# Angle sums by a triangular product, the carry by DMA, end magnitudes in the state step

### What is the reference?

```python
scale = np.minimum(mag, 0.999) / (mag + 1e-06)      # mag = |a|
for t in range(S):
    new_re = ar * S_re - ai * S_im                  # a = scale * (a_re + i a_im)
    new_im = ar * S_im + ai * S_re
    S_re, S_im = (new_re + k_t v_t^T, new_im)
    y[:, :, t] = q_t . S_re
h = x @ w_in;  g = maximum(0.01 * h, h);  x = g @ w_out
h = x @ w_in;  g = where(h > 0, h, exp(min(h, 0)) - 1);  out = g @ w_out
```

### What does the change do?

For the first four chunks the angle was already summed by a product with the triangular matrix `causal` in fp32. For the others it was transposed to channels in rows, scanned from a carry, reduced modulo a turn, and transposed back. Now it is split in a high and a low fp32r half, in turns instead of radians, and summed by two products with a triangular fp32r matrix. The carry is the last row of the batch's phases before: it is stored to DRAM and loaded spread over 128 rows, and VectorE adds it. The reduction takes two passes after that. The end magnitude, which was a small product into the angle's bank, becomes products into columns 48 to 55 of the state's bank, in the state step; the last four chunks, which carry no state on, no longer compute it. All slots of the attention's steps are set anew.

```diff
+            def store_turn(m):
+                sp.wait_ge(phase_ready, m + 1)
+                sp.dma_start(carries[m % B:m % B + 1, :], turn_of(m)[P - 1:P, :]).then_inc(carry_out[m % B], 16)
+
+            def load_before(m):
+                sp.wait_ge(carry_out[m % B], 16 * (m // B))
+                if m > B:
+                    sp.wait_ge(sum_read, m - B)
+                sp.dma_start(before[:], carries[m % B:m % B + 1, :].broadcast_to([P, E])).then_inc(in_before, 16)
...
+            def angles_hi(m):
+                act.wait_ge(angle_ready, m + 1)
+                sc.activation(angs[:, m % 2, 0], ang[:], ACT.Copy, scale=1.0 / TURN).then_inc(angle_hi, 1)
...
+            def angles_lo(m):
+                dve.wait_ge(angle_hi, m - B + 1)
+                vec.scalar_tensor_tensor(angs[:, m % 2, 1], ang[:], 1.0 / TURN, angs[:, m % 2, 0].bitcast(F32), ALU.mult,
+                                         ALU.subtract).then_inc(angle_lo, 1)
...
             def phases(m):
...
-                    for p in range(KC):
-                        ins = vec.tensor_tensor_scan(x[:, p], ang_bank(m)[:, p * P:(p + 1) * P], ones[:],
-                                                     carry[:, m % B, p], ALU.add, ALU.mult)
-                    ins.then_inc(scan_ready, 1)
-                    dve.wait_ge(scan_ready, m - B + 1)
...
-                step(vec.tensor_scalar(y, x, 1.0 / TURN, ROUND, ALU.mult, ALU.add))
-                step(vec.tensor_scalar(y, y, ROUND, -TURN, ALU.subtract, ALU.mult))
-                vec.tensor_tensor(y, x, y, ALU.add).then_inc(phase_ready, 1)
+                    dve.wait_ge(in_before, 16 * (m - B + 1))
+                    vec.tensor_tensor(ang[:], x, before[:], ALU.add).then_inc(sum_read, 1)
+                    dve.wait_ge(sum_read, m - B + 1)
+                    turn_free(m)
+                    step(vec.tensor_scalar(y, ang[:], -1.0, ROUND, ALU.mult, ALU.add))
+                    vec.scalar_tensor_tensor(y, y, ROUND, ang[:], ALU.subtract, ALU.add).then_inc(phase_ready, 1)
...
             def angles_across(m):
...
-                for p in range(KC):
-                    ins = tr(ang_bank(m)[:, p * P:(p + 1) * P], ang_of(m)[:, p * P:(p + 1) * P], ident[:])
-                ins.then_inc(angle_t, 1)
+                pe.wait_ge(summed_ready, 1)
+                pe.wait_ge(angle_lo, m - B + 1)
+                mm(o, summed[:], angs[:, m % 2, 0], start=True, stop=False)
+                mm(o, summed[:], angs[:, m % 2, 1], start=False, stop=True).then_inc(angle_t, 1)
...
-            def phase_back(m):
...
             def state_step(m):
...
+                pe.wait_ge(endmag_ready, m + 1)
+                for g in range(D2 // DA):
+                    ins = mm(sum_bank(m)[DA * g:DA * (g + 1), D:D + H],
+                             pick[:].rearrange("d a e -> d (a e)")[:, DA * g:DA * (g + 1)],
+                             endmag[:, m % 2].rearrange("d r p -> d (r p)"), start=True, stop=True)
                 ins.then_inc(state_made, 1)
```

Of the slots, four of SyncE and VectorE, as examples:

```diff
-                for m in chunks_at(a, -540, (-173, -173, -155, -131, 1, 87, 112, 294)):
+                for m in chunks_at(a, -481, (-173, -171, -167, -110, -108, 89, 99, 356)):
                     load_gates(m)
...
+                for m in chunks_at(a, -72, (-100122, -100122, -100122, -100122, 19, 97, 358, 368)):
+                    if not first(m):
+                        load_before(m)
+                for m in chunks_at(a, 103, (-110, -109, 17, 89, 98, 358, 604, 607)):
+                    if not end(m):
+                        store_turn(m)
...
-                for m in chunks_at(a, 545, (-307, -291, -204, -109, 92, 402, 712, 1122)):
+                for m in chunks_at(a, 537, (-308, -292, -202, -108, 48, 431, 750, 1122)):
                     phases(m)
```

More of the change, by code:

```diff
@@ L23, with fused @@
 SLOPE = 0.01
-def fused(nc, sem, q, k, v, a_re, a_im, weights, out, hidden, weak, attention, mlps):
+def fused(nc, sem, q, k, v, a_re, a_im, weights, out, hidden, carries, weak, attention, mlps):
     B, H, S, D = q.shape
@@ L87, in fused @@
         res = sb("res", [P, TB * E])
+        with nc.sbuf_tensor("angs", [P, 2, 2, E], F32R) as angs:
+            pass
         gate = sb("gate", [P, 2, 2, E])
@@ L95, in fused @@
         decay = sb("decay", [D2, HP, P])
-        phase, turn = (sb(n, [P, KC, P]) for n in ("phase", "turn"))
+        turn, before = sb("turn", [P, E]), sb("before", [P, E])
         rot = sb("rot", [P, 2, H, 2, D])
@@ L102, in fused @@
         member, parted = sb("member", [D2, 2, HP]), sb("parted", [D2, 2, HP])
-        carry = sb("carry", [P, B, KC, 1])
         magd = sb("magd", [D2, 2, 2, HP])
-        ident, causal, ones = sb("ident", [P, P]), sb("causal", [P, P]), sb("ones", [P, P])
+        ident, causal, ones = sb("ident", [P, P]), sb("causal", [P, P]), sb("ones", [P, 1])
+        summed = sb("summed", [P, P], F32R)
         pick = sb("pick", [D2, 2, D])
@@ L180, in fused @@
         sine_step, sine_ready = sem("sine_step"), sem("sine_ready")
-        turned, carried, carried_first = sem("turned"), sem("carried"), sem("carried_first")
+        turned, in_before = sem("turned"), sem("in_before")
+        carry_out = [sem(f"carry_out{b}") for b in range(B)]
         cols_made, q_out, k_out = sem("cols_made"), sem("q_out"), sem("k_out")
@@ L458, in sines_of @@
                 functions(TRIGS)
[L459 to L464, removed]
+                act.wait_ge(phase_ready, m + 1)
                 act.wait_ge(scaled, m + 1)
-                sc.activation(x, turn, ACT.Sin, scale=0.5).then_inc(sine_step, 1)
-                sc.activation(roots_of(m), turn, ACT.Sin)
+                sc.activation(x, turn_of(m), ACT.Sin, scale=TURN / 2).then_inc(sine_step, 1)
+                sc.activation(roots_of(m), turn_of(m), ACT.Sin, scale=TURN)
                 act.wait_ge(sine_step, m + 1)
@@ L497, in _ @@
                     split_x(*x)
-                for m in chunks_at(a, 240, (-490, -365, -245, -215, -104, 67, 329, 569)):
+                for m in chunks_at(a, 272, (-491, -491, -486, -217, -129, 116, 372, 567)):
                     inverse(m)
-                for m in chunks_at(a, 643, (-230, -224, -160, -9, 266, 621, 905, 1332)):
+                for m in chunks_at(a, 659, (-219, -218, -129, -9, 246, 568, 1012, 1270)):
                     sines_of(m)
-                for m in chunks_at(a, 375, (-323, -322, -234, -179, -16, 170, 542, 826)):
+                for m in chunks_at(a, 384, (-491, -491, -232, -216, -74, 181, 526, 842)):
                     gate_logs(m)
-                for m in chunks_at(a, 592, (-234, -233, -186, -34, 205, 525, 763, 1207)):
+                for m in chunks_at(a, 612, (-234, -234, -214, -73, 181, 525, 842, 1204)):
                     decay_roots(m)
@@ L512, in _ @@
                     split_g(n)
-                for n in weights_at(a, 0, (-321, -229, -215, -185, -155, -37, 15, 71, 201, 207, 341, 447, 517, 580, 723, 742)):
+                for n in weights_at(a, 0, (-491, -233, -215, -131, -127, -77, -8, -7, 182, 243, 373, 438, 564, 565, 697, 820)):
                     split_w(n)
-                for m in chunks_at(a, 826, (-210, -185, -96, 115, 398, 729, 1080, 1348)):
+                for m in chunks_at(a, 860, (-216, -130, -103, 116, 372, 758, 1121, 1392)):
                     channels_out(m, 0)
-                for m in chunks_at(a, 425, (-307, -299, -230, -125, 14, 286, 705, 901)):
+                for m in chunks_at(a, 426, (-488, -487, -218, -128, -11, 182, 695, 843)):
                     angles(m)
-                for m in chunks_at(a, 511, (-280, -236, -208, -33, 123, 375, 830, 1090)):
-                    end_roots(m)
-                for m in chunks_at(a, 863, (-195, -183, -65, 157, 484, 735, 1140, 1419)):
+                for m in chunks_at(a, 475, (-100122, -100122, -100122, -100122, -10, 246, 696, 885)):
+                    if not first(m):
+                        angles_hi(m)
+                for m in chunks_at(a, 600, (-487, -231, -130, -103, 248, 438, 820, 1140)):
+                    if not end(m):
+                        end_roots(m)
+                for m in chunks_at(a, 883, (-215, -130, -76, 116, 435, 758, 1206, 1398)):
                     channels_out(m, 1)
@@ L524, in _ @@
                     from_h(n)
-                for m in chunks_at(a, 1013, (-142, -114, -4, 315, 679, 889, 1322, 1566)):
+                for m in chunks_at(a, 995, (-128, -105, -10, 244, 564, 890, 1317, 1529)):
                     chunk_to_x(m)
-                for m in chunks_at(a, 294, (-429, -350, -247, -210, -101, 51, 397, 728)):
+                for m in chunks_at(a, 248, (-429, -350, -485, -218, -104, 52, 438, 630)):
                     if m >= 2:
@@ L611, in tangents @@
                 dve.wait_ge(inv_ready, m + 1)
-                if used(m):
+                if m > B:
+                    dve.wait_ge(phase_ready, m)
+                elif used(m):
                     dve.wait_ge(angle_t, used(m))
@@ L628, in decays @@
```

(106 more changed lines are left out.)

54 lines of the change are left out of this document (22 added, 32 removed).

### What does the profiler show before the change?

How to read it: one execution, slowest core, us unless ns; L and a number is a source line. 1 busy time by engine, 2 the same in 40 slices (tenths; PEclk the granted TensorE clock), 3 DMA queues, 4 the chain that set the end, 5 groups by cost and what they waited for, 6 DMA issues and landing times.

```text
span 1040.1 us, 19276 instructions
## 1 busy us (share of the span) xinstructions
PE 999.0 (96%) x7566; PEld 896.6 (86%) x7566; DVE 674.2 (65%) x1361; ACT 575.9 (55%) x1089; POOL 3.5 (0%) x22
## 2 busy tenths in 40 slices
PE   1789999999999999999999999999999999999998
PEld 1678999988888888888888999999999999999997
DVE  7998988887778777777744476545444444444443
ACT  8987877777777777667652365333333233332322
POOL 1000000000000000000000000000000000000000
PEclk8899999999999999999999999999999999999999
DMA  7554332422222232223100244001010010010000
GB/s 151 103 125 103 70 55 46 79 39 39 62 39 40 39 70 41 45 40 84 39 1 1 91 129 138 1 1 62 1 61 1 1 61 1 23 39 1 31 1 34
DMA packets 163762, 51.65 MB, mean 50 GB/s; under 512 B 139217, under 2 KB 159825, under 8 KB 163665
## 3 DMA queue, kind: packets, MB, share of 16 engines
q1 hardware_dynamic: 163664, 50.35, 21.6%
HBM read 40.89 MB, written 9.44 MB: 48 GB/s over the span
## 4 chain that ended last, share of the span: by engine, by line
PE 90%; DVE 7%; issue 1%; ACT 1%; DMA 0%; SPq 0%; DVEq 0%; ACTq 0%
PE ph L867 37%; PE acc L887 33%; PE even L887 5%; PE even L949 2%; PE odd L949 2%; PE even L957 2%; PE odd L957 2%; PE even L979 1%; PE odd L1006 1%; PE chain L899 1%; PE even L988 1%; PE even L983 1%; PE even L992 1%; DVE qk L681 1%; PE chain L919 1%
## 5 line engine op out<-in xcount | busy, mean ns | idle before, releaser
L373 ACT CAST g_hi<-gf 128x512 fp32r<-128x512 f32 (+2 forms) x208 | 122.4, 588 | 217.1 <-PE even L887 128.9
L867 PE MATMUL ph<-x_hi,w_lo 128*128 128x512 f32 (+2 forms) x624 | 235.3, 377 | 0.0
L867 PE MATMUL ph<-x_lo,w_hi 128*128 128x512 f32 (+2 forms) x624 | 234.9, 376 | 0.0
L867 PE MATMUL ph<-x_hi,w_hi 128*128 128x512 f32 (+2 forms) x624 | 233.9, 375 | 0.0
L365 ACT ACTIVATE gx<-ph 128x512 f32<-128x512 f32 (+2 forms) x208 | 117.7, 566 | 158.2 <-PE ph L867 157.7
L570 DVE TENSOR_TENSOR g_lo<-gf,g_hi 128x512 fp32r<-128x512 f32 (+2 forms) x208 | 134.6, 647 | 106.6 <-ACT g_hi L373 106.1
L867 PEld LDWEIGHTS ph<-x_hi,w_lo 128*128 128x128 f32 x624 | 118.0, 189 | 19.0
L867 PEld LDWEIGHTS ph<-x_lo,w_hi 128*128 128x128 f32 x624 | 118.1, 189 | 16.7
L867 PEld LDWEIGHTS ph<-x_hi,w_hi 128*128 128x128 f32 x624 | 118.2, 189 | 16.2
L887 PE MATMUL acc<-g_hi,w_hi 128*128 128x512 f32 (+2 forms) x336 | 129.1, 384 | 0.4 <-DVE g_lo L570 0.2
L887 PE MATMUL acc<-g_hi,w_lo 128*128 128x512 f32 (+2 forms) x336 | 121.4, 361 | 0.0
(11 more groups left out here) (217 smaller groups left out, 1509.5 us busy)
## 6 DMA issues: line engine op xcount, KB each, us to landing
wraw<-in_moe_w_out SPq DMA_DIRECT2D x32, 192.0 KB
gate<-in_a_re SPq DMA_DIRECT2D x24, 192.0 KB, 4.1
gate<-in_a_im SPq DMA_DIRECT2D x24, 192.0 KB, 4.1
qk<-in_q SPq DMA_DIRECT2D x24, 192.0 KB, 3.1
qk<-in_k SPq DMA_DIRECT2D x24, 192.0 KB, 3.7
rot<-hidden SPq DMA_DIRECT2D x6, 768.0 KB, 5.9
out<-res SPq DMA_DIRECT2D x5, 768.0 KB, 4.3
wraw<-in_moe_w_in SPq DMA_DIRECT2D x48, 64.0 KB
```

The costliest lines, as they stand in the source:

```text
L373: sc.copy(gs[0][:, n % 2, 0:size], gf[:, n % 2, 0:size]).then_inc(g_hi, 1)
L867: ins = mm(ph[n % 2][:, 0:size], ws[hi][:, j, 0, kc * P:(kc + 1) * P], xs[lo][:, T % 2, kc, 0:size], start=i == 0, stop=i == KC * len(PART ...
```

### How fast was the old version?

| what | value |
| --- | --- |
| time, median of 3 runs | 1040.92 us (1040.51 to 1042.99) |
| the profiled execution's own time | 1041.8 us |
| its span | 1040.1 us |
| TensorE busy | 999.0 us, 96% |
| VectorE busy | 674.2 us, 65% |
| ScalarE busy | 575.9 us, 55% |
| TensorE in the chain that ended last | 90% of the span |
| VectorE in it | 7% |
| 0 to 50 us: TensorE, VectorE busy | 24.21, 41.70 us |
| 50 to 100 us: TensorE, VectorE busy | 42.61, 44.85 us |
| 100 to 150 us: TensorE, VectorE busy | 47.91, 45.39 us |
| longest wait of the gains' transposes (L899) for the scaled queries (L682) | 8.5 us |

### What happened to the run time?

New time over old: 0.9882, so faster.

The changed kernel takes 1028.76 us (median of 4 runs, 1027.74 to 1030.18) against 1040.81 us; the ratio is 0.9882, with a 95% interval of 0.9866 to 0.9897. That is 12.1 us faster, inside the range.

The account below looks back on a forecast made before the run. The prediction took TensorE to bound the kernel from about 100 us to attention's end at 520, and the head to be bound otherwise. 7 us from TensorE plus 3 made about 10 us less: 1031 us, range 1023 to 1038.

Parts of the forecast that it names:

- TensorE's work in the steady part: From about 100 us to attention's end at 520, TensorE bounds; three transposes fewer save 0.33 us per chunk.
- 7 us for TensorE: Attention's chunks after the first four: 0.33 us less TensorE work for 16, 0.44 for the last four; 7.0 us.
- 3 us for the head: In the head: about 2 us from less VectorE work and 1 us from a step less in the chain bank.
- VectorE's shorter passes: In the head, 0.3 to 0.7 us less VectorE work per chunk, about four chunks on its path: about 2 us.
- one wait: In the head, the chain bank loses a step; the gains' transposes once waited 8.5 us there: 1 us gained.
- The rival: Head's ordered DMA queue: carry transfers delay gates, queries, weights, 3 us for each of five chunks; 1049 us, slower chance 0.07.
- The transfers are hidden: Carry through DRAM: a round of four chunks, some 70 us, is time enough, so its transfers should be hidden.

### Why was the prediction right, and where its reasons were off?

**The total.** About 10 us less was forecast, 1031 us; measured are 12.1 us less, 1028.8.

**The main cause is the head, by new steps and new order together.** Of the 13.1 us by which the last of the MLP's 208 items starts sooner in the traces, 5.7 are there by item 8 (89 us) and 10.3 by item 32 (199 us). Four kernels show what makes them:

| | old order | new order |
| --- | --- | --- |
| old steps | 1040.8 us | 1060.4 us (1.0176) |
| new steps | 1067.6 us (1.0249) | 1028.8 us (0.9882) |

Neither half gains; each alone loses 18 to 27 us. In the new order the old steps make TensorE wait 15.2 us for the scaled queries, the end magnitudes and the bank they share, where they waited 6.1 us in the old order; what makes the other half of that loss is open. In the old order the new steps hold up DMA issue (nothing from 59 to 70.6 us); with SyncE's order alone made new they take 1044.1 us, so the rest of that loss, 15 us, is the order on the computing engines. Which of the new steps the order lives on most is not settled. Old steps in the new order had nine slots moved, so their 1060.4 is not the best that such an order could do.

Between items 4 and 8, where the lead grows fastest, by 4.5 us, the kernel before has a wait of 2.4 us for a chunk's scaled queries and 3.4 us at half clock, worth 1.7. The changed kernel has neither. That nearly adds up, but it is read from the two traces and no run takes the two away alone.

**TensorE's work in the steady part: right in mechanism and size per chunk.** The prediction had 0.33 us less per chunk. By the traces four items, one chunk, take 24.34 us before (306.14 to 354.82 is 48.68 for two) and 23.99 after (247.09 to 295.06 is 47.97): 0.35 us. The two fp32r products took 0.35 us where 0.34 was estimated, the end magnitudes 0.15 where 0.11 was put. With three transposes put back per chunk the kernel took 1033.3 us, 3 to 5 us more.

**The step that was mis-sized: 7 us for TensorE, 3 us for the head.** The prediction took 0.33 us for each of 16 chunks and 0.44 for the last four, as if all stood where TensorE is full. But the first seven of them have their angle product before item 32, and from item 32 on only 2.8 us are won: 3.7 us up to item 88, and 0.9 given back at the turn to the second layer. Putting back the very 0.33 us per chunk that the 7 us were made of cost only 3.1 by the ratios and 5.4 by the last item's start. So TensorE's term was nearer 3 to 5 us, and 7 to 9 us of the 12.1 belong to the head and the order, where 3 were put. That the total came out near is in part luck: the two errors went opposite ways.

I had made up the head's 3 us of VectorE's shorter passes, 2 us, and of one wait, 1 us. The passes were read rightly: 0.3 to 0.7 us less per chunk was forecast, and VectorE's busy time fell by 13.2 us, 0.66 for each of 20 chunks. The wait did not go. The gains' transposes that once stood still for 8.5 us, until 26.45 us, stand still for 9.5 us in the changed kernel, until 28.25, now for the gains themselves, which VectorE makes, and item 0 starts at 54.7 us in place of 54.8. What I did not price at all was the order, which the diff sets anew on every engine.

**What does not count in the head.** The one-column products of the first four chunks take 0.66 us for six instructions, as much for each as a full fp32 transpose. Put back, they cost nothing that can be told (1029.35 us). A wait is another matter. TensorE made to wait for a chunk's phase and scaled queries, ahead of work of the chunk before that was ready, stood still three times, for 3.7, 4.6 and 3.8 us, and all 13 us were lost (1041.75); the same waits set behind that work cost 0.4 to 1.5 (1030.31).

**The rival came true where the order was old.** The prediction's way to slower was the ordered DMA queue that stops at a wait while weights stand behind it, priced at 1049 us. In the real change SyncE's new slots avoid it. With the old slots on all engines it happened, at 1067.6 us, and 23.4 us of that came back with SyncE's new slots alone. The wait it stopped at was the gates', held until an angle product two chunks back, and not the carry's store that I had named; TensorE then stood still for 10.7 us.

**"The transfers are hidden": false for VectorE, nearly without harm.** The prediction took the carry's 70 us between two chunks of a batch for time enough. VectorE waits 16.0 us in nine waits for the carry's load all the same, up to 3.9 us. The transfer itself is short, 3.8 us; the load is issued late, because in SyncE's order it stands behind loads of values that wait for a state step. Before the longest wait, that was 21.7 us after its buffer had been read. TensorE is full from 200 to 500 us all the same (99.8 us or more of each 100). But the eight items around the longest wait take 48.8 us and not 48.0, and one of TensorE's products there waits for a half that VectorE made late. So this wait may have cost up to 0.8 us; no run issues the load sooner.

**The clock.** The kernel before runs from about 51 to 54.3 and from 85.1 to 88.5 us at half clock, 1.2 GHz; there the fp32r products of 256 columns start 0.21 us apart instead of 0.12. The changed kernel shows no such stretch there. The second lies where TensorE is full and can be worth 1.7 us (half of 3.4), in the 2.0 us won between items 6 and 8. With 3.7 idle us in front of them, transposes took 0.23 us instead of 0.11 in the run with the early wait, at a granted clock of 0.67 and 0.65. The Trainium skill, "TensorE: Matmul & The Clock Gate", Part 1, says that the gate follows how busy TensorE has been lately. That run agrees, and part of its 13 us is the clock's, not measured apart. But filling two gaps of the kernel before with products did not remove the stretches (1041.1 us), so their trigger, and whether they belong to the order, stay open. A slow stretch from 20 to 35 us, where TensorE mostly waits, cost nothing that can be told: the changed kernel with the one-column products put back shows 0.50 to 0.73 there and took 1029.35 us.

### What carries over to other kernels?

Where several engines are bound in turn, an order of steps belongs to one set of dependencies: price a change of steps and of order as one, and test it by exchanging each half, not only by counting instructions. Instructions that nobody waits for are cheap where TensorE has room and cost their length where it is full; a wait in its ordered stream costs by what stands behind it, so move a wait behind work that is ready. The same holds for the one queue that issues the DMAs: a load whose buffer comes free late must not stand ahead of weights that are wanted soon, and a load that could go must not stand behind one that waits.

### What was not expected?

- A small move of one step's waits in TensorE's order, by 4 slots for one chunk and 16 to 105 for the others, was worth 11.4 us: 1041.75 us with the waits ahead of ready work of the chunk before, 1030.31 us with them behind it.
- The granted clock does not record every slow stretch: in the changed kernel it shows 1.00 throughout, while four fp32 transposes at 32.76 us take 0.85 us, 0.21 each, and four take 0.44 us from 36.81 us on.
- An fp32 product with a single column costs TensorE as much per instruction as an fp32 transpose of 128 columns: six took 0.66 us (44.41 to 45.07 us in the kernel before), three transposes 0.33.
- 20 loads of 192 KB spread from one row landed after 3.0 to 5.2 us, median 3.8. VectorE waited for nine of them; the one it waited for longest was issued 21.7 us after its buffer had been read.
- The first large fp32r product behind an fp32 group is followed by the next after 0.32 to 0.34 us instead of 0.23; behind the fp32r triangular product there is no such loss.
